# Zero rows at fixed places ahead of each expert's rows, tiles that end with their expert's rows, and y stored downwards

**Trace summary.** How to read it: one execution, slowest core, us unless ns; L and a number is a source line. 1 busy time by engine, 2 the same in 40 slices (tenths; PEclk the granted TensorE clock), 3 DMA queues, 4 the chain that set the end, 5 groups by cost and what they waited for, 6 DMA issues and landing times.

```text
span 860.8 us, 18328 instructions
## 1 busy us (share of the span) xinstructions
PE 825.0 (96%) x6221; PEld 741.1 (86%) x6221; DVE 515.2 (60%) x1085; ACT 390.6 (45%) x727; POOL 151.7 (18%) x234
## 2 busy tenths in 40 slices
PE   6999998897999999999999999999999999999994
PEld 3877776697999999999998888888888888888884
DVE  5588877886787887887873354354354354344331
ACT  5555554353877767777752323323233233233221
POOL 3667776520000000000000001001001001001001
PEclk8999999797999999999999999999999999999998
DMA  6677778579999989899921001100100100100000
GB/s 187 157 189 208 211 215 230 177 240 303 283 279 271 284 263 273 256 275 290 319 83 32 15 1 33 36 0 31 37 0 30 37 0 30 37 0 30 1 1 30
DMA packets 74605, 115.72 MB, mean 134 GB/s; under 512 B 10920, under 2 KB 43208, under 8 KB 74552
## 3 DMA queue, kind: packets, MB, share of 16 engines
q1 hardware_dynamic: 71864, 106.37, 42.3%
q0 software_dynamic: 2688, 8.68, 2.8%
HBM read 97.18 MB, written 17.83 MB: 134 GB/s over the span
## 4 chain that ended last, share of the span: by engine, by line
PE 78%; POOL 9%; issue 5%; DMA 3%; DVE 2%; SPq 2%; ACT 1%; POOLq 0%; another core or an unknown queue 0%; DVEq 0%; ACTq 0%
PE psum L1577 46%; PE psum L1699 5%; PE psum L1698 5%; PE psum L1697 5%; PE psum L1649 4%; PE psum L1651 4%; PE psum L1650 4%; POOL zT L690 3%; POOL prob_T L664 2%; POOL x_by_expert L700 2%; PE psum L1569 1%; PE psum L1676 1%; PE psum L1520 1%; POOL v_weighted L674 1%; PE psum L1475 1%
## 5 line engine op out<-in xcount | busy, mean ns | idle before, releaser
L1433 DVE TENSOR_TENSOR gated_lo<-gated,gated_hi 128x512 fp32r<-128x512 f32 x72 | 49.8, 692 | 182.3 <-ACT gated_hi L939 171.3
L934 ACT ACTIVATE sigm_sb<-psum 128x512 f32<-128x512 f32 x72 | 43.1, 598 | 251.3 <-PE psum L1577 236.5
L1577 PE MATMUL psum<-nT_hi,w_gv_hi 128*128 128x512 f32 x432 | 122.8, 393 | 1.8 <-DVE nT_lo L1420 1.8
L1577 PE MATMUL psum<-nT_lo,w_gv_hi 128*128 128x512 f32 x432 | 122.5, 392 | 0.0
L1577 PEld LDWEIGHTS psum<-nT_lo,w_gv_hi 128*128 128x128 f32 x432 | 81.5, 189 | 18.0
L764 POOL DMA_INDIRECT out<-out_rows,slot_idx x24 | 23.3, 969 | 389.7 <-ACT out_rows L948 384.2
L1577 PEld LDWEIGHTS psum<-nT_hi,w_gv_hi 128*128 128x128 f32 x432 | 79.0, 189 | 14.6 <-issue 2.1
L1577 PE MATMUL psum<-nT_hi,w_gv_lo 128*128 128x512 f32 x288 | 89.1, 391 | 0.0
L1697 PE MATMUL psum<-w_out_hi,gated_hi 128*128 128x320 f32 x288 | 89.1, 309 | 0.0
L1699 PE MATMUL psum<-w_out_hi,gated_lo 128*128 128x320 f32 x288 | 89.0, 309 | 0.0
L1698 PE MATMUL psum<-w_out_lo,gated_hi 128*128 128x320 f32 x288 | 88.9, 309 | 0.0
(11 more groups left out here) (226 smaller groups left out, 1587.7 us busy)
## 6 DMA issues: line engine op xcount, KB each, us to landing
w_raw<-w SPq DMA_DIRECT2D x38, 640.0 KB, 6.4
w_raw<-w SPq DMA_DIRECT2D x38, 512.0 KB
w_raw<-w SPq DMA_DIRECT2D x76, 128.0 KB
kv_tok<-tok SPq DMA_DIRECT2D x24, 324.0 KB
qk_sb<-qk SPq DMA_DIRECT2D x48, 160.0 KB
x_tile<-x_by_expert SPq DMA_DIRECT2D x12, 386.0 KB, 3.1
y_sorted<-y_tile SPq DMA_DIRECT2D x12, 323.0 KB, 5.7
og_tok<-o_tok SPq DMA_DIRECT2D x24, 160.0 KB, 4.7
```

Source lines behind the costliest of these rows:

```text
L934: nc.scalar.activation(sigm_sb[f % 2][:], bank[2 * (f % 2)][:], ACT.Sigmoid).then_inc(sig_ready, 1)
L1433: dve.tensor_tensor(gated_lo[f % 4][:], gated[f % 2][:], gated_hi[f % 4][:].bitcast(F32), ALU.subtract).then_inc(hv_lo, 1)
L1577: m = mm(dst, w, x, start=(n == 0), stop=(n == len(terms) - 1))
```

**Old kernel.**

| what | value |
|---|---|
| median of 3 runs | 860.68 us (858.24 to 862.46) |
| span of the profiled execution | 860.8 us |
| TensorE busy | 825.0 us, 96% |
| VectorE, ScalarE, GpSimd busy | 515.2, 390.6, 151.7 us |
| mean granted TensorE clock | 0.973 |
| DMA busy share, slice 129 to 151 us | 0.8 to 0.9, 230 GB/s |
| DMA busy share, slice 151 to 172 us | 0.5 to 0.6, 177 GB/s |
| DMA busy share, 185 to 190 and 200 to 205 us | 0.94, 1.00 |

**Computes.**

```python
x = attention(q, k, v, gates)          # (3072, 320), six chunks of 128 steps per batch entry
logits = x @ w_gate                    # 8 experts
e_idx = argmax(logits, axis=1)         # one expert per token, known only at run time
for e in range(8):
    mask = e_idx == e
    h = np.maximum(x[mask] @ w1[e], 0.0)      # 320 -> 1024
    out[mask] = gate_w[mask, None] * eom[mask, e, None] * (h @ w2[e])
xn = out / rms(out) * rms_g
result = (silu(xn @ w_gate2) * (xn @ w_val) @ w_out)   # 320 -> 1536 -> 320
```

**Change tried.** The region of each expert now begins with 256 zero rows at fixed places, and its own rows start behind them (`region_start` has the base 256). SyncE writes three of these blocks before it waits for the scattered rows of tile 0 and six after the load of tile 0's rows; the eight writes at counted places, and the table `cnti` that they read, are gone. VectorE works out `last_row`, the latest row at which a tile can begin and still end with its expert's rows, and takes the smaller of it and the old row. The tables of stores count down from the end of `y_sorted`, and the last layer reads it from the end.

```diff
--- before.py
+++ after.py
@@ -75,6 +75,7 @@
 NEG = -1.0e30
 RANKC = 256
 COUNTC = 464
+ZERO_FIRST = 3
 EPS = 1e-6
 
 def build(nc, qk, tok, o_tok, ig, fg, wg, wog, w1, w2, wgv, wou, rms_g, out):
@@ -127,17 +128,16 @@
         units_begun = sb("units_begun", [P, E * NK], F32)
         tiles_past = sb("tiles_past", [P, NTE * E], F32)
         tiles_begun = sb("tiles_begun", [P, NTE * E], F32)
-        by_expert = sb("by_expert", [P, 22, E], F32)
+        by_expert = sb("by_expert", [P, 24, E], F32)
         picking = sb("picking", [P, 5 + NPICK, E], F32)
         pick_value = sb("pick_value", [P, 4], F32)
         pick_exp = sb("pick_exp", [P, NPICK], I32)
         pick_row = sb("pick_row", [P, NPICK], I32)
-        by_tile = sb("by_tile", [P, 10, NTE], F32)
+        by_tile = sb("by_tile", [P, 12, NTE], F32)
         zero = sb("zero", [P, XW], F32)
 
         rowi = sb("rowi", [P, NTE], I32)
         expi = sb("expi", [P, NTE], I32)
-        cnti = sb("cnti", [P, E], I32)
         stori = sb("stori", [P, NTE], I32)
         norm_small = sb("norm_small", [P, 8, SUB], F32)
         c_rows = sb("c_rows", [P, SUB, CW], F32)
@@ -298,7 +298,6 @@
         tail_doubled = sem("tail_doubled")
         meta_kept = sem("meta_kept")
         meta_moved = sem("meta_moved")
-        cnt_table = sem("cnt_table")
         tables_ready = sem("tables_ready")
         zero_made = sem("zero_made")
         zero_rows = sem("zero_rows")
@@ -503,7 +502,7 @@
                 sp.dma_start(y_sorted[bass.ds(to, w), :].rearrange("(s p) n -> p s n", p=P), y_tile[:, 0:w // P]).then_inc(e_stored, 16)
 
             def c_load(t):
-                yr = y_sorted[bass.ds(t * TC, TC), :].rearrange("(s p) n -> p s n", p=P)
+                yr = y_sorted[bass.ds((NTC - 1 - t) * TC + TE, TC), :].rearrange("(s p) n -> p s n", p=P)
                 sp.dma_start(c_rows[:, :, 0:DM], yr[:, :, 0:DM]).then_inc(c_in, 16)
                 sp.dma_start(c_rows[:, :, DM:CW], yr[:, :, DM - TAIL:YW]).then_inc(c_in, 16)
 
@@ -524,11 +523,18 @@
             w2_load(0, ex)
             row = picked_begin(0)
             sp.wait_ge(zero_made, 2)
-            for n in range(TE // TS):
-                sp.dma_start(x_by_expert[IDLE + n * TS:IDLE + (n + 1) * TS], zero[:]).then_inc(zero_rows, 16)
+
+            def zero_ahead(e):
+                sp.dma_start(x_by_expert[e * RS:e * RS + TE, :].rearrange("(s p) n -> p s n", p=P),
+                             zero[:].unsqueeze(1).to_broadcast([P, TE // P, XW])).then_inc(zero_rows, 16)
+
+            for e in range(ZERO_FIRST):
+                zero_ahead(e)
             for g in range(FIRST_PICK + 1):
                 rows_scattered(g)
             x_load(0, TE, row)
+            for e in range(ZERO_FIRST, E + 1):
+                zero_ahead(e)
             ex = picked_number(1)
             w1_load(1, ex, (0,))
             row = picked_begin(1)
@@ -536,17 +542,12 @@
             x_load(1, TE, row)
             w1_load(1, ex, (1,))
             w2_load(1, ex)
-            sp.wait_ge(cnt_table, 1)
-            for e in range(E):
-                n_e = sp.value_load(cnti[0:1, e:e + 1], min_val=0, max_val=NTOK)
-                sp.dma_start(x_by_expert[bass.ds(n_e + e * RS, TE), :].rearrange("(s p) n -> p s n", p=P),
-                             zero[:].unsqueeze(1).to_broadcast([P, TE // P, XW])).then_inc(zero_rows, 16)
             sp.wait_ge(tables_ready, 1)
             ex = expert_of(2)
             w1_load(2, ex, (0,))
             sp.wait_ge(tables_ready, 2)
             row = row_of(2)
-            sp.wait_ge(zero_rows, 16 * (E + TE // TS))
+            sp.wait_ge(zero_rows, 16 * (E + 1))
             rows_scattered(NC - 1)
             x_load(2, TE, row)
             w1_load(2, ex, (1,))
@@ -562,10 +563,10 @@
                     sp.dma_start(gv_raw[r * 64:r * 64 + TAIL, 2], wgv[2 * P:DM, c]).then_inc(wlast_in, 16)
                 sp.dma_start(out_raw[:], wou[bass.ds(n * P, P), :]).then_inc(wlast_in, 16)
 
-            expert_store(0, TE, 0)
+            expert_store(0, TE, NTOK)
             last_load(0)
             expert_loads(3, TE)
-            expert_store(1, TE, TE)
+            expert_store(1, TE, NTOK - TE)
             last_load(1)
             sp.wait_ge(store_rows, 1)
             with sp.Fori(4, NFULL) as j:
@@ -638,7 +639,7 @@
             def constants():
                 pool.affine_select(out=tri[:], in_=tri[:], compare_op=ALU.is_ge, fill=0.0, base=-1,
                                    pattern=[[1, P]], channel_multiplier=-1).then_inc(const_made, 1)
-                for t, pattern, base in ((earlier_first[:], [[-1, E]], E), (region_start[:], [[RS, E]], 0),
+                for t, pattern, base in ((earlier_first[:], [[-1, E]], E), (region_start[:], [[RS, E]], TE),
                                          (unit_start[:], [[0, E], [TS, NK]], 0),
                                          (tile_index[:, 0:NFULL], [[1, NFULL], [0, E]], -NPICK),
                                          (tile_index[:, NFULL:NTE], [[1, NHALF], [0, E]], 0),
@@ -1285,12 +1286,11 @@
                 dve.wait_ge(table_step, ts[0])
 
             (cnt, units, pairs, ones, last_pair, first_pair, last_full, first_full, full, half, last_half, first_half,
-             offset, offset_half, spare, jump, single, singles_to, lone, whole, rest, end) = (by_expert[:, n] for n in range(22))
+             offset, offset_half, spare, jump, single, singles_to, lone, whole, rest, end, last_row, last_row_half) = (by_expert[:, n] for n in range(24))
             more = units_begun[:].rearrange("p (e k) -> p e k", e=E)
             rank_read(NC - 1)
             dve.wait_ge(counted, 3)
             rank_choose(NC - 1)
-            dve.tensor_copy(cnti[:], cnt).then_inc(cnt_table, 1)
             rank_sum(NC - 1)
             tab(dve.scalar_tensor_tensor(out=rest, in0=taken, scalar=-float(TE), in1=cnt, op0=ALU.mult, op1=ALU.add))
             tab(dve.tensor_tensor(more, rest.unsqueeze(2).to_broadcast([P, E, NK]), unit_start[:], ALU.is_gt))
@@ -1307,7 +1307,10 @@
                  dve.scalar_tensor_tensor(out=single, in0=pairs, scalar=-2.0, in1=units, op0=ALU.mult, op1=ALU.add))
             tab(dve.tensor_tensor_scan(singles_to, ones, single, last_pair[:, E - 1:E], ALU.mult, ALU.add))
             tab(dve.scalar_tensor_tensor(out=lone, in0=singles_to, scalar=float(NREST) + 0.5, in1=single, op0=ALU.is_lt, op1=ALU.mult))
-            tab(dve.tensor_tensor(whole, pairs, lone, ALU.add))
+            pair(dve.tensor_tensor(whole, pairs, lone, ALU.add),
+                 dve.tensor_tensor(end, cnt, region_start[:], ALU.add))
+            pair(dve.tensor_scalar(last_row, end, -float(IDLE + TE), None, ALU.add),
+                 dve.tensor_scalar(last_row_half, end, -float(IDLE + TS), None, ALU.add))
             x_low(1, TE)
             w1_low(1, 0)
             pairs = whole
@@ -1337,18 +1340,23 @@
             pair(dve.tensor_reduce(by_tile[:, 1], past, AX.X, ALU.add),
                  dve.tensor_scalar(by_tile[:, 2], by_tile[:, 0], float(E - 1), None, ALU.min))
             dve.tensor_copy(expi[:], by_tile[:, 2]).then_inc(tables_ready, 1)
-            tab(dve.scalar_tensor_tensor(out=by_tile[:, 3], in0=by_tile[:, 0], scalar=float(E) - 0.5, in1=tile_row[:], op0=ALU.is_lt, op1=ALU.mult))
+            pair(dve.tensor_tensor(past[:, 0:NFULL], begun[:, 0:NFULL], last_row.unsqueeze(1).to_broadcast([P, NFULL, E]), ALU.mult),
+                 dve.tensor_tensor(past[:, NFULL:NTE], begun[:, NFULL:NTE], last_row_half.unsqueeze(1).to_broadcast([P, NHALF, E]), ALU.mult))
+            pair(dve.tensor_reduce(by_tile[:, 10], past, AX.X, ALU.add),
+                 dve.scalar_tensor_tensor(out=by_tile[:, 3], in0=by_tile[:, 0], scalar=float(E) - 0.5, in1=tile_row[:], op0=ALU.is_lt, op1=ALU.mult))
             tab(dve.scalar_tensor_tensor(out=by_tile[:, 4], in0=by_tile[:, 3], scalar=float(IDLE), in1=by_tile[:, 1], op0=ALU.add, op1=ALU.add))
-            dve.tensor_copy(rowi[:], by_tile[:, 4]).then_inc(tables_ready, 1)
+            tab(dve.scalar_tensor_tensor(out=by_tile[:, 11], in0=by_tile[:, 10], scalar=float(IDLE), in1=by_tile[:, 4], op0=ALU.add, op1=ALU.min))
+            dve.tensor_copy(rowi[:], by_tile[:, 11]).then_inc(tables_ready, 1)
 
             def store_table():
-                tab(dve.tensor_tensor(end, cnt, region_start[:], ALU.add))
                 tab(dve.tensor_tensor(past, begun, end.unsqueeze(1).to_broadcast([P, NTE, E]), ALU.mult))
                 tab(dve.tensor_reduce(by_tile[:, 5], past, AX.X, ALU.add))
                 tab(dve.tensor_tensor(by_tile[:, 6], by_tile[:, 5], by_tile[:, 4], ALU.subtract))
                 tab(dve.scalar_tensor_tensor(out=by_tile[:, 7], in0=by_tile[:, 6], scalar=0.0, in1=tile_rows[:], op0=ALU.max, op1=ALU.min))
                 tab(dve.tensor_tensor_scan(by_tile[:, 8], ones_tile[:], by_tile[:, 7], 0.0, ALU.mult, ALU.add))
                 tab(dve.tensor_tensor(by_tile[:, 9], by_tile[:, 8], by_tile[:, 7], ALU.subtract))
```

(2 more changed lines are left out.)

**Outcome.** New time over old: 0.9951, so close to no change.

| what | before | after |
|---|---|---|
| median of 10 runs each | 860.05 us (857.28 to 864.25) | 855.87 us (853.46 to 856.86) |
| ratio | | 0.9951, 95% interval 0.9931 to 0.9971 |
| span of the profiled execution | 860.8 us | 854.8 us, its own time 856.55 us |
| TensorE busy | 825.0 us | 821.6 us |
| VectorE busy | 515.2 us | 517.4 us |

On another chip the changed kernel took 853.82 us beside 860.11 us, ratio 0.9931 (0.9904 to 0.9957). The change is worth 4 to 6 us.

The account below looks back on a forecast made before the run. TensorE was taken to bound the expert stage. Gains of 4.2 and 2.5 us, together 6.7 us, less 1.1 us of table operations, gave 5.6 us and a time of 855 us, range 850.5 to 860 us.

Parts of the forecast that it names:

- The pause for tile 2's rows: TensorE, done with tile 1's first layer at 200.8 us, idles until tile 2's rows land; 4.2 us expected back.
- The half clock after that pause: TensorE's clock at 0.50 from 205 to 210 us, costing 2.5 us of full-speed work, all expected back.
- Why the rows were late: SyncE spends 10.36 us from 185.86 us on eight zero writes, issuing tile 2's row load only at 200.44 us.
- The new table operations: On VectorE ahead of tile 1's weight subtraction, for which TensorE already waits 2.77 us; 1.1 us added, all exposed.
- The low clock after the pause in tile 1: TensorE's clock of 0.66 from 195 to 200 us, claimed to stay because the pause before it stays.
- The slower side: Six zero blocks, 2.4 MB, ahead of tile 1's weights take 13 us, delaying its loads: 865 us; slower by over 0.5%: 0.07.

**Why the prediction was right, and where it was not.**

The prediction said 855 us; 855.87 us was measured, against 860.05 us before. The main cause of the gain is that 3.2 MB of zeros are no longer written just when tile 2's rows and first weights are wanted. With the eight blocks put back at their old place, and all the rest of the change kept, the kernel took 859.15 us, ratio 1.00 to the kernel before, and the time from tile 1's first transpose to tile 3's rose from 37.95 to 41.77 us: the gain was gone. With the changed kernel plus the same bytes written at about the old time by another engine, and nobody waiting for them, it took 862.14 us, and that stretch was 44.42 us.

- **The pause for tile 2's rows, 4.2 us expected back.** Right: 4.21 us fell to 0.33 us, 3.9 us. The load went out at 196.74 us and not by 195 us, and landed just after TensorE was ready for it.
- **The half clock after that pause, 2.5 us expected back.** Right: from 205 to 210 us the granted clock rose from 0.50 to 1.00, and the stretch from tile 2's transposes to tile 3's shrank from 17.75 to 15.42 us, 2.3 us. In both kernels with the late bytes, where TensorE had paused 3.2 and 5.3 us, that stretch was 17.0 and 16.9 us.
- **Why the rows were late.** Only in part right. The prediction had SyncE spend 10.36 us on the eight writes and issue the load behind them. The trace of the kernel before has one link more: the last write was issued at 195.84 us, took 4.44 us to land, and only then did the load go out. The bytes count at least as much as the issues. With the writes at fixed addresses in the same place SyncE was done in 7.73 us, but the last one took 10.49 us to land and the load went out no sooner. With the bytes alone, issued by ScalarE, the load took 9.82 us to land instead of 5.60 us and TensorE paused 5.30 us for it. The issues alone, eight tiny writes with hardly a byte, took 9.95 us of SyncE; the kernel took 856.27 us, no more than the change itself. But they too sent the load out later, 19.6 us after tile 1's first transpose instead of 16.8 us. That was hidden because TensorE was ready for the rows only after 23.2 us, against 20.5 us in the kernel before, where the issues alone would have left it waiting for an estimated 2.8 us. How the 4.21 us of the kernel before divide between issues and bytes stays open. The sum does not depend on it, because the observed pause was priced.
- **The new table operations, 1.1 us, all exposed.** Right, and a little small. VectorE reached the weight subtraction ahead of tile 1's second half 10.52 us after the start of the table work instead of 9.31 us, 1.2 us. A kernel with early zeros and without the new operations came to that second half 1.22 us sooner after tile 1's first transpose than the changed kernel (15.40 against 16.62 us): all of it is exposed. With the operations issued four times, each further copy cost 1.45 us. On TensorE the cost stands in two pauses: 2.77 us grew to 3.60 us ahead of the second half, and one of 1.02 us, which the prediction did not have, opened ahead of the first.
- **The low clock after the pause in tile 1, expected to stay.** It stayed, at 0.66 from 195 to 200 us. It is worth having: in the kernel with early zeros and without the new operations the clock stayed at 1.00 after a pause of 2.78 us, and the products behind it were done 1.36 us sooner. In the kernel before it was low after a pause of 2.77 us, so what decides it stays open.
- **The slower side, zeros in front of tile 1's loads, 865 us.** Tile 1's rows were not waited for. The wait came one tile earlier: tile 0's rows were waited for 2.66 us, because of the three blocks written ahead of them (on one chip 1.64 us with these blocks ahead and 0.42 us with none). No cost of it at the end could be measured: with no blocks ahead of the experts' rows the kernel took 855.18 us beside 853.82 us with them, on one chip.

The terms add up in the profiled runs: 3.92 and 2.33 us gained, 1.77 us given back, 4.48 us from tile 1 to tile 3, where 5.6 us had been forecast. The 1.77 us are 1.2 us of table work and 0.56 us because TensorE reached tile 1 0.36 us sooner and VectorE's table work began 0.20 us later. That 0.56 us is not shown to be the change's: the table work began either 3.5 or 4.1 us after tile 1's first transpose in every profiled run, and 4.1 us also in the kernel without the early blocks. The profiled spans differ by 6.0 us: 0.36 us up to tile 1, these 4.48 us, and 1.16 us behind tile 3, where two profiled runs of the changed kernel differ by 0.8 us and the kernels of the experiments by 2 us and more. The medians differ by 4.2 us, with an interval of 2.5 to 5.9 us. So that the forecast came within 0.9 us of the measured median is in part luck: its gain of 5.6 us was 1.1 us too large for the stretch that it priced and 1.4 us too large for the medians, and the median of three runs from which it was taken off, 860.68 us, was 0.6 us above that of ten.

**What to carry to other kernels.**

A write that nobody needs soon still delays the load behind it, in two ways: by the time that it takes to issue, and by the bytes that stand in the DMA engines when the critical load goes out. Here cutting the issue time from 10.36 to 7.73 us brought the load out no sooner while the bytes were there. Before calling one of the two harmless, see when the waiting engine is ready: a delay of 2.8 us was hidden here only because that engine had become as late itself. Move such bytes to where they meet no critical load; at the turn between two stages no cost of them could be measured, and spread over the stage before it, 3.6 MB gave back 5 of the 6.3 us that the change had won on that chip. When a stage differs by a few microseconds from one execution to the next, as attention does here, compare two markers inside one execution: one pair of medians here suggested a gain of 4 us that the markers, and a second run, did not bear out.

**What had not been expected of the hardware.**

A large elementwise operation on GpSimd stopped VectorE. While GpSimd ran a subtraction of 128x1024 for 2.40 us, one VectorE operation on 128x8 elements took 2.36 us in place of 0.17 us, and a second took 1.26 us beside the next GpSimd operation of 1.31 us; both had two inputs in SBUF. The operations between them took 0.16 or 0.17 us, but ran in the gap between the two GpSimd operations, so they show nothing of operations with one input. The Trainium skill, in "GPSIMD Engine Reference", section "Specifications", lists GpSimd's SBUF interfaces as shared with VectorE, with contention for instructions with two SBUF inputs; this trace agrees, with 2.36 and 1.26 us for two such instructions, and shows more than a slowdown: each ended only when GpSimd's operation did.

TensorE's clock after a pause is not settled by the length of the pause. After 2.77 us in the kernel before, the granted clock was 0.66 from 195 to 200 us; after 2.78 us in the run with early zeros and the old tables, it was 1.00 from 216 to 226 us. After 2.75 us in the run with the table operations four times, it was 0.74 over the next 3 us. After the pauses of 3.6 us and more in tiles 1 and 2 it fell in every profiled run, at once (1.01 instead of 0.64 us for the first three products of a half) or about a microsecond later. What decides it after the shorter pauses these runs do not show.
